# Block 0 of a fused convolution and two-layer MoE kernel: near and far steps in banks of their own, block 1's softmax moved to the opening

**Profile.** One profiled execution on the slowest core, in us unless ns is written; L12 is line 12 of the kernel. 1 busy time (PEld: TensorE's weight loads), 2 busy tenths in 40 slices (PEclk: granted clock), 3 DMA queues, 4 the chain that ended last, 5 costly groups with the idle time before them and its releaser, 6 DMA issues.

```text
span 1180.1 us, 26125 instructions
## 1 busy us (share of the span) xinstructions
PE 1174.9 (100%) x10389; PEld 1017.4 (86%) x10389; DVE 874.6 (74%) x1337; ACT 635.3 (54%) x1107; POOL 45.3 (4%) x42
## 2 busy tenths in 40 slices
PE   9999999999999999999999999999999999999998
PEld 7899998888888888888888888888888888888987
DVE  8898787868778686786867769677696776865565
ACT  6657456464563645536455463654636546364565
POOL 7340000000000000000000000000000000000000
PEclk9999999999999999999999999999999999999999
DMA  6312030110302102020020300203002030100000
GB/s 216 116 46 62 3 78 1 36 45 5 75 1 51 29 8 73 2 63 17 9 71 1 76 5 12 68 1 79 1 14 65 1 80 1 21 26 3 13 7 21
DMA packets 80129, 44.28 MB, mean 38 GB/s; under 512 B 54693, under 2 KB 70819, under 8 KB 79905
## 3 DMA queue, kind: packets, MB, share of 16 engines
q1 hardware_dynamic: 79888, 42.62, 14.0%
q10 hardware_dynamic: 144, 0.20, 0.0%
HBM read 30.99 MB, written 11.80 MB: 36 GB/s over the span
## 4 chain that ended last, share of the span: by engine, by line
PE 98%; DVE 1%; ACT 0%; DMA 0%; issue 0%; DVEq 0%
PE up_pair L1130 36%; PE acc L1145 25%; PE up_pair L1136 18%; PE acc L1152 16%; PE acc L1441 0%; PE acc L1448 0%; PE acc L1449 0%; PE acc L1442 0%; PE acc L1443 0%; PE acc L1130 0%; PE acc L1136 0%; DMA taps<-in_weight_gen_dram 0%; DVE sum_odd L818 0%; PE acc L1528 0%; ACT L734 0%; DVE prod_odd L818 0%
## 5 line engine op out<-in xcount | busy, mean ns | idle before, releaser
L1130 PE MATMUL up_pair<-in_hi,up_hi 64*128 64x512 f32 x1264 | 347.6, 387 | 0.2 <-DVE hidden L930 0.2
L1130 PE MATMUL up_pair<-in_lo,up_hi 64*128 64x512 f32 x1268 | 347.6, 386 | 0.0
L1130 PE MATMUL up_pair<-in_hi,up_lo 64*128 64x512 f32 x1268 | 347.6, 386 | 0.0
L1152 PE MATMUL acc<-hid_hi,dn_tail 64*128 64x512 f32 x862 | 332.9, 386 | 0.0
L1145 PE MATMUL acc<-hid_lo,dn_hi 64*128 64x512 f32 x862 | 332.9, 386 | 0.0
L1145 PE MATMUL acc<-hid_hi,dn_hi 64*128 64x512 f32 x862 | 332.8, 386 | 0.0
L1145 PE MATMUL acc<-hid_hi,dn_lo 64*128 64x512 f32 x862 | 332.8, 386 | 0.0
L1152 PE MATMUL acc<-hid_lo,dn_tail 64*128 64x512 f32 x862 | 332.8, 386 | 0.0
L938 DVE TENSOR_TENSOR hid_lo<-hidden,hid_hi 128x512 fp32r<-128x512 f32 x439 | 305.8, 697 | 2.3 <-ACT hid_hi L622 1.5
L933 DVE SCALAR_TENSOR_TENSOR hidden<-hidden,up_pair 128x512 f32<-128x512 f32 x250 | 171.6, 687 | 182.9 <-ACT hidden L615 182.6
L615 ACT ACTIVATE hidden<-up_pair,half_col 128x512 f32<-128x512 f32 x250 | 172.0, 688 | 208.3 <-DVE hid_lo L938 146.0
(11 more groups left out here) (176 smaller groups left out, 1437.2 us busy)
## 6 DMA issues: line engine op xcount, KB each, us to landing
window<-in_x_dram SPq DMA_DIRECT2D x24, 288.0 KB
window<-in_x_dram SPq DMA_DIRECT2D x15, 384.0 KB, 4.6
out_dram<-out_rows SPq DMA_DIRECT2D x360, 16.0 KB, 1.5
turned_dram<-in_turned SPq DMA_DIRECT2D x56, 96.0 KB, 3.8
out_main<-turned_dram SPq DMA_DIRECT2D x14, 256.0 KB, 2.9
in_tail<-turned_dram SPq DMA_DIRECT2D x28, 128.0 KB, 3.1
stage<-in_moe_w_out_dram SPq DMA_DIRECT2D x7, 384.0 KB, 3.9
taps<-in_weight_gen_dram SPq DMA_DIRECT2D x1, 1344.0 KB, 6.8
```

The source lines that it names most:

```text
L1130: return nc.tensor.matmul(dst[:, :], w[lane[half], col:col + P], a[lane[half], :], start=first and product == 0, stop=False)
L1152: return nc.tensor.matmul(acc[y][1], dn_tail[y][lane[half], k, :], a[lane[half], n % RING, :], start=half == HIGH and product == 0 and k == 0,
```

**Starting point.**

| quantity | before |
|---|---|
| median of 3 runs | 1182.11 us (1182.07 to 1182.21) |
| profiled execution | 1181.89 us, span 1180.1 us |
| PE busy | 1174.9 us (100%), 10389 matmuls |
| DVE busy | 874.6 us (74%) |
| ACT busy | 635.3 us (54%) |
| POOL busy | 45.3 us (4%) |
| mean granted TensorE clock | 0.999 of full speed |
| chain that ended last | PE 98%, DVE 1% |

**Task.**

```python
w = weight_gen - np.max(weight_gen, axis=-1, keepdims=True)      # (2, 4096, 8 heads, 7 taps)
w = np.exp(w)
w = w / (np.sum(w, axis=-1, keepdims=True) + 1e-09)
out = np.einsum('bshk,bskhg->bshg', w, x_unf)                    # x_unf: 7 shifted rows of x
x = out.reshape(B * S, D)
g = x @ w_gate
silu = g * (1.0 / (1.0 + np.exp(-g)))
x = (silu * (x @ w_val)) @ moe_w_out
h = x @ w_in
return (h * np.clip(h + 3.0, 0.0, 6.0) / 6.0) @ moe2_w_out
```

**Modification.** Block 0's steps 0 and 1 (near) and 2 and 3 (far) are summed in banks of their own (`acc_pair[1]` and `acc_pair[2]`), and the tails in `up_pair[1]`, instead of all main columns in one pair. The near part closes as soon as its last half product is there, and is split while the far part is still summed. The first two up tiles take near hi, near lo, far hi and far lo in turn and end with the products that need the low weights (product 1); tile 1 moves to `acc_pair[1]`, tile 2 to `up_pair[1]`. GpSimd forms its second product in two parts. Block 1's taps are loaded right behind block 0's; their maximum is taken by VectorE before block 0's normalisation, subtracted by GpSimd, and the exponential and the load of the Silu table run on ScalarE ahead of the weights.

```diff
@@ -207,8 +207,10 @@
 
         def gated_pair(i, n):
             if isinstance(i, int) and i < 2:
-                if n == 2:
+                if n == 2 - (i == 0):
                     return acc_pair[i + 1]
+                if (i, n) == (0, 2):
+                    return up_pair[1]
                 if (i == 0) == (n > 2):
...
@@ -331,9 +336,22 @@
 
         def main_banks(b):
 
-            return acc_pair[1 if b == 0 else 2][:, :, 0:STEPS * TAIL]
+            assert b > 0
+            return acc_pair[2][:, :, 0:STEPS * TAIL]
 
         tail_banks = acc_pair[2][halves[0], :, STEPS * TAIL:]
+
+        def main_part0(part):
+            return acc_pair[1 if part is near else 2][:, :, 0:P].rearrange("p h (b c) -> p h b c", c=P // 2)
+
+        def main_columns0(half, t):
+            banks = acc_pair[1 if t < near.stop else 2]
+            return banks[:, half, 0:P].rearrange("p (b t q) -> p b t q", t=STEPS // 2, q=SQ)[:, :, t % (STEPS // 2), :]
+
+        def part_by_lane(ap, part):
+            return ap.rearrange("p (h b c) -> p h b c", h=2, b=2)[:, :, :, part.start * SQ:part.stop * SQ]
+
+        tail_banks0 = up_pair[1][halves[0], :, 0:STEPS * TAIL]
 
         def columns_of(banks, half, t):
             return banks[:, half, :].rearrange("p (b t q) -> p b t q", t=STEPS, q=SQ)[:, :, t, :]
@@ -428,6 +446,8 @@
 
                 at = steps_of(0)
                 sp.dma_start(taps[:, 0:TAPS], taps_by_p[:, ROTATE * TAPS:(ROTATE + 1) * TAPS]).then_inc(s_taps0, 16)
+                sp.dma_start(taps[:, TAPS:2 * TAPS], taps_by_p[:, (ROTATE + 1) * TAPS:(ROTATE + 2) * TAPS]
+                             ).then_inc(s_taps_next, 16)
                 sp.dma_start(window[:, FIRST_ROWS * D:WIN * D], x_by_p[:, (at - HALO + FIRST_ROWS) * D:(at + STEPS) * D]
                              ).then_inc(s_window0, 16)
                 sp.dma_start(window[:, 0:FIRST_ROWS * D], x_by_p[:, (at - HALO) * D:(at - HALO + FIRST_ROWS) * D]
...
@@ -483,8 +503,6 @@
             load_window0()
             for q in range(2):
                 load_piece(q)
-            sp.dma_start(taps[:, TAPS:2 * TAPS], taps_by_p[:, (ROTATE + 1) * TAPS:(ROTATE + 2) * TAPS]
-                         ).then_inc(s_taps_next, 16)
             for q in range(2, OWN - 1):
                 load_piece(q)
...
@@ -536,11 +554,15 @@
             nc.gpsimd.affine_select(out=ident[:, :], in_=ident[:, :], compare_op=ALU.not_equal, fill=1.0,
                                     base=0, pattern=[[-1, P]], channel_multiplier=1).then_inc(s_const, 1)
 
-            def product0(j, dst):
-                return nc.gpsimd.tensor_tensor(dst[:, :].rearrange("p (c g) -> p c g", g=G),
-                                               window[:, j * D:(j + STEPS) * D].rearrange("p (c g) -> p c g", g=G),
-                                               pool_taps[:, :, j:j + 1].to_broadcast([P, HEADS, G]), ALU.mult)
-
+            def product0(j, dst, part=slice(0, STEPS)):
+                heads = slice(part.start * H, part.stop * H)
+                return nc.gpsimd.tensor_tensor(
+                    dst[:, :].rearrange("p (c g) -> p c g", g=G)[:, heads, :],
+                    window[:, j * D:(j + STEPS) * D].rearrange("p (c g) -> p c g", g=G)[:, heads, :],
+                    pool_taps[:, heads, j:j + 1].to_broadcast([P, heads.stop - heads.start, G]), ALU.mult)
+
+            pool.wait_ge(s_tap_max, 2)
+            shift_on(nc.gpsimd, HEADS, 2 * HEADS).then_inc(s_shifted, 1)
             pool.wait_ge(s_norm0, 2)
             nc.gpsimd.tensor_tensor(pool_taps, exps0,
                                     denom[:, :].unsqueeze(2).to_broadcast([P, HEADS, K]), ALU.mult).then_inc(s_pool_taps, 1)
@@ -548,7 +570,8 @@
             pool.wait_ge(s_window0, 16)
             product0(5, prod_even).then_inc(s_pool_set, 1)
             pool.wait_ge(s_halo0, 16)
-            product0(2, in_turned).then_inc(s_pool_set, 1)
+            for part in (near, far):
+                product0(2, in_turned, part).then_inc(s_pool_set, 1)
 
 
...
@@ -627,12 +650,14 @@
 
             def input0_hi_main():
                 act.wait_ge(s_in_main, 1)
-                for half, s in ((0, s_in0_half), (1, s_in1_hi)):
-                    nc.scalar.copy(by_lane(inp[1]["hi"][:, :])[:, half, :], main_banks(0)[:, half, :]).then_inc(s, 1)
-
-            def input0_hi_tail(half):
+                nc.scalar.copy(part_by_lane(inp[1]["hi"][:, :], near), main_part0(near)).then_inc(s_in0_half, 1)
+                act.wait_ge(s_in0_far, 1)
+                nc.scalar.copy(part_by_lane(inp[1]["hi"][:, :], far), main_part0(far)).then_inc(s_in1_hi, 1)
+
+            def input0_hi_tail():
                 act.wait_ge(s_in_banks, 1)
-                return nc.scalar.copy(by_lane(inp[1]["tail_hi"][halves[half], :]), tail_banks).then_inc(s_in0_tail, 1)
+                for half in halves:
+                    nc.scalar.copy(by_lane(inp[1]["tail_hi"][half, :]), tail_banks0).then_inc(s_in0_tail, 1)
 
             def input1_hi_main(b):
...
@@ -721,17 +746,14 @@
             nc.scalar.activation(warm[:, 0:1], half_col[:, :], ACT.Exp)
             act.wait_ge(s_shifted, 1)
             nc.scalar.activation(exps0, heads_all[:, 0:HEADS, :], ACT.Exp).then_inc(s_exp, 1)
-            for q in range(2):
-                weight_hi(q)
-            input0_hi_main()
-            input0_hi_tail(0)
-            weight_hi(2)
-            act.wait_ge(s_lo0_tail, 1)
-            input0_hi_tail(1)
-            weight_hi(3)
             act.wait_ge(s_shifted, 2)
             exponentials(TAPS, 2 * TAPS)
             nc.scalar.activation(warm[:, 1:2], half_col[:, :], ACT.Silu)
+            for q in range(3):
+                weight_hi(q)
+            input0_hi_main()
+            input0_hi_tail()
+            weight_hi(3)
             periods(act, period)
 
...
@@ -783,16 +805,6 @@
                     return nc.vector.reciprocal(denom[:, :], denom[:, :])
                 return nc.vector.tensor_tensor(w, w, denom[:, :].unsqueeze(2).to_broadcast([P, HEADS, K]), ALU.mult)
 
-            def shift_early1():
-
-                most = up_pair[1][:, :, SUMS + TAPS2:]
-                v = heads_all[:, HEADS:2 * HEADS, :].rearrange("p (a h) k -> p a h k", a=2)
-                dve.wait_ge(s_taps_next, 16)
-                nc.vector.tensor_reduce(most, v, AX_X, ALU.max).then_inc(s_tap_max, 1)
-                dve.wait_ge(s_tap_max, 2)
-                nc.vector.tensor_tensor(v, v, most.unsqueeze(3).to_broadcast([P, 2, HEADS // 2, K]), ALU.subtract
-                                        ).then_inc(s_shifted, 1)
-
             def shift_early2():
                 dve.wait_ge(s_taps_rest, 32)
...
@@ -808,7 +820,7 @@
                 dve.wait_ge(s_norm0, 1)
                 nc.vector.reciprocal(denom[:, :], denom[:, :]).then_inc(s_norm0, 1)
                 dve.wait_ge(s_norm0, 2)
-                zt = taps_in_banks(up_pair[1])
+                zt = up_pair[0][:, 1, 0:TAPS].rearrange("p (a h k) -> p a h k", a=2, k=K)
                 nc.vector.tensor_tensor(zt, exps0.rearrange("p (a h) k -> p a h k", a=2),
                                         denom[:, :].rearrange("p (a h) -> p a h", a=2).unsqueeze(3).to_broadcast(
...
@@ -939,11 +951,11 @@
                                         as_f32(hid_hi[:, n % RING, :]), ALU.subtract).then_inc(s_hid_lo, 1)
 
             def input0_lo_main():
-                for half, s in ((0, s_in0_half), (1, s_in1_hi)):
-                    dve.wait_ge(s, 1)
-                    last = nc.vector.tensor_tensor(by_lane(inp[1]["lo"][:, :])[:, half, :], main_banks(0)[:, half, :],
-                                                   by_lane(as_f32(inp[1]["hi"][:, :]))[:, half, :], ALU.subtract)
-                last.then_inc(s_in1_lo, 1)
+                for part, s_hi, s_lo in ((near, s_in0_half, s_lo0_near), (far, s_in1_hi, s_in1_lo)):
+                    dve.wait_ge(s_hi, 1)
+                    nc.vector.tensor_tensor(part_by_lane(inp[1]["lo"][:, :], part), main_part0(part),
+                                            part_by_lane(as_f32(inp[1]["hi"][:, :]), part),
+                                            ALU.subtract).then_inc(s_lo, 1)
 
             def input1_lo_main(b):
                 dve.wait_ge(s_in1_hi, 2 * b + 1)
@@ -951,10 +963,11 @@
                                         by_lane(as_f32(inp[1]["hi"][:, :])), ALU.subtract).then_inc(s_in1_lo, 1)
 
             def input0_lo_tail():
-                for k, (half, s) in enumerate(zip(halves, (s_lo0_tail, s_in1_lo))):
-                    dve.wait_ge(s_in0_tail, k + 1)
-                    nc.vector.tensor_tensor(by_lane(inp[1]["tail_lo"][half, :]), tail_banks,
-                                            by_lane(as_f32(inp[1]["tail_hi"][half, :])), ALU.subtract).then_inc(s, 1)
+                dve.wait_ge(s_in0_tail, 2)
+                for half in halves:
+                    last = nc.vector.tensor_tensor(by_lane(inp[1]["tail_lo"][half, :]), tail_banks0,
```

(159 more changed lines are left out.)

**Outcome.** The edit hardly moved the run time (+0.14%).

The changed kernel takes 1183.71 us (median of 22 runs, 1183.40 to 1184.41), the kernel before 1182.09 us (1181.97 to 1182.21) beside it: a ratio of 1.0014, 95% interval 1.0009 to 1.0020. It is 1.62 us slower; 1.1 us faster was forecast. The spread of its runs is 1.0 us, where that of the kernel before is 0.2 us. The profiled execution took 1183.53 us with a span of 1181.7 us and a granted clock of 1.0 of full speed, 1.6 us more than the span before.

The account below looks back on a forecast made before the run. TensorE was taken as the bound from 16.58 us, with fixed matmul work, so only the opening counts: 1.3 us less there, 0.2 taken off for late loads and semaphore waits, predicted 1181.0 us, range 1180.3 to 1181.8.

Parts of the forecast that it names:

- run without a wait: TensorE from 16.58 us, where the opening hands over: no recorded wait and fixed matmul work, so only the time before changes.
- strongest way to a slower time: Second taps land after 4.5 us, VectorE's products slip by 0.8 us, POOL's low weights slip behind: 1182.5 us; slower 0.02.
- The gain of the opening: TensorE before the fourth tile's begin: that point comes at 15.3 instead of 16.58 us, 1.3 us less.
- a deduction: 0.2 us taken off for taps 0.1 to 0.4 late, which push back window and weights, and for small semaphore waits.
- The first up: Opening: near half complete near 9.8 us, its 0.38 us rounding ends near 10.2 instead of 10.8; first up was at 10.94.
- 18 pairs without a gap: TensorE's first tiles: after some 3 pairs, the far remainder is there at about 11.2 us; 18 more pairs take 4.1 us.
- Exponential and table load: ScalarE in the opening: both, including the 1.28 us table load, lie in its idle time after block 0's exponent.
- the maximum fits VectorE's: Block 1's added maximum, about 0.4 us, fits VectorE's 0.53 us wait if the taps land by 3.7 us.
- near 15.1, in time: Tile 0 ends near 13.7 us, its Silu and product near 15.1, in time for the fourth tile's begin at 15.3.

**Why the prediction was wrong.**

**The main cause, which the sum left out.** The prediction took it that from the begin of tile 3 on TensorE would run without a wait, as before, and so it counted only what the opening gains. That step failed. The changed kernel moves tile 1 to the spare bank pair and tile 2 to the second up pair, and tile 4 uses this second up pair too. TensorE issues the begin of tile 4 directly behind the last matmul of tile 2, so it idles for Silu (0.60 us) and product (0.69 us) and the handovers between: 1.44 us in the trace. Counted from start to start the place costs about 1.7 us, since pairs otherwise start every 0.23 us, before the one ahead has ended; less the 0.16 us gained ahead of it that makes about 1.6 us, and 1.62 us were measured. Before, tile 2 had the spare pair, and tile 4 took over from tile 1, whose product ended at 18.05 us, 0.7 us before TensorE came to it. With the wait of tile 4 for tile 2's product put alone into the kernel before, which has no need of it, that kernel took 1183.72 us, 1.67 us more; the changed kernel takes 1.62 us more. With the rest of tile 3 issued between the two the changed kernel took 1182.69 us, 1.0 us less than without that edit. The diff showed it all: the map of tiles to pairs, and the edited wait (`n in ((3,) if i == 0 ...)`), which for tile 4 asks for the tile two back instead of three. The prediction put no price on either.

**Late loads do not carry it.** The prediction's strongest way to a slower time was a late load of the second taps. They came in time; block 1's maximum ran at 3.61 us, in VectorE's idle time. With block 1's softmax and its load put back to their old places the changed kernel still took 1183.48 us, 1.43 us more than before, with the same 1.44 us wait.

**The gain of the opening was 0.16 us where 1.3 us (1.1 after a deduction) was forecast.** Two terms were mis-sized.

- The first up was forecast at 10.2 us and came at 10.86 (before: 10.94). About half of the miss is the window's load: it is issued behind the second taps, and the first product waited for it until 5.82 us instead of starting at 5.51, which moves all of VectorE's products by 0.31 us. The other half is a step that the forecast left out. It let the first up start as soon as ScalarE had rounded the near part. With the softmax and its load put back that part was rounded at 10.32 us, but the program issues the transposes of the far part and of the tails ahead of the first up, and the last of these began at 10.33; the first up came at 10.52, 0.42 us sooner than before and not the 0.7 us (10.94 to 10.2) that were counted. The next matmul, which needs the near remainder, came 0.57 us after it, and by the begin of tile 3 0.29 us of the gain were left. The Trainium skill says in "DMA: Bandwidth & Descriptors", section "Queues, rings and completion order", that each of the DMA engines consumes a ring's descriptors in order; this trace fits that, as the window came at least 0.31 us later when 112 KB were put ahead of it.
- From the first up to the begin of tile 3, 5.56 us passed (before: 5.64), where 21 pairs at 0.23 us need 4.8 us and 5.1 us were forecast. The forecast took "18 pairs without a gap". In the trace near lo starts 0.37 us after near hi instead of 0.12 (VectorE begins this remainder at 10.75, when near hi is ready), and the start after it comes 0.22 us on instead of 0.12. Then the starts spread at two places where a matmul waits for one issued shortly before: 12.05 to 12.28 for a half pair that needs 0.12 and 12.28 to 12.62 for a pair that needs 0.23, and 13.56 to 13.89 for another pair. That is about 0.7 us in all, 0.3 us of it at these two places; the kernel before has one place of this kind. The new order has more, since it takes the two tiles in small portions.

**What was right, and what it was worth.** Exponential and table load do fit ScalarE's idle time (4.68 to 6.6 us), the Silu of tile 0 no longer waits for them, and the maximum fits VectorE's. But alone this gave 1182.01 us, no difference to the 1182.05 us of before: the late window costs 0.28 us at the first up, and 0.18 us of it are back by tile 3. The forecast had tile 0's Silu and product done "near 15.1, in time". With the softmax move alone the Silu was done at 15.27, and the product was made from 15.94 to 16.62, because VectorE was still on block 1's normalisation; the forecast left VectorE's queue out of this step. In the full changed kernel the product ended at 16.37 and the begin of tile 3 came at 16.42, right behind it. Nor did the new banks need the move: without it the table load ended at 14.69, before the last matmul of tile 0 had ended (14.83), and the Silu started at 14.89.

The two parts taken alone add up to 1.43 - 0.04 = 1.39 us of loss, against 1.62 us together. Of the 0.2 us between, 0.13 us stand at the begin of tile 3 already (16.42 against 16.29 with the softmax put back). That fits the late window, but no run separates it from the rest of the move.

**Why the loss is not made good later.** Behind tile 4 TensorE is the bound with no recorded wait, in both kernels. The begin of tile 4 is 1.48 us late, the first up of block 1 1.55 us, the whole kernel 1.62 us.

**What to carry to other kernels.**

When a change renames buffers, write down for every step who had the buffer last and how much work lies between the two in the consumer's own order; a spare buffer helps only at the step at which it breaks such a pair up, and moving it one tile forward put an idle time of 1.44 us there. An edited wait in a diff, here from three tiles back to two, is a statement on this distance and is to be priced before any gain. A part that is ready sooner helps only if its consumer has nothing issued ahead of it: here the transposes stood before the first up, and block 1's normalisation before tile 0's product. And a small load that is put ahead of a larger one on the start path costs what it delays, though it is itself in time.

**What the runs showed of the hardware.**

A matmul that waits for one issued just ahead of it costs more than its place in line: with the rest of tile 4 directly behind its begin, the next start came 0.46 us after the last and the following one 0.34 us after that, for 0.23 us each, so 0.34 us were lost, with no idle mark in the trace. The second part of it (0.34 us for 0.23) also stands behind waits for VectorE, as from 20.23 to 20.56 in the changed kernel. In the first ups two places of this kind cost about 0.3 us.

In three of these traces a small VectorE instruction ended only with the GpSimd instruction beside it. The same 128x32 `TENSOR_SCALAR` in block 1's normalisation took 1.02 us in the changed kernel and 0.18 us with the softmax put back. VectorE and GpSimd in the changed kernel:

```profile
13.70 1.02 DVE L803 TENSOR_SCALAR denom<-denom 128x32 f32<-128x32 f32 x1
```

```profile
13.40 1.28 POOL L583 TENSOR_TENSOR up_lo<-mid_main,up_hi 128x512 fp32r<-128x512 f32 x1
```

And VectorE with the softmax put back:

```profile
13.85 0.18 DVE L802 TENSOR_SCALAR denom<-denom 128x32 f32<-128x32 f32 x1
```

In the changed kernel it ends 0.04 us after GpSimd's instruction, and so it does in the kernel before (0.66 us long, until 14.92, GpSimd until 14.88) and with the softmax moved alone (0.88 us, until 15.21, GpSimd until 15.17). With the softmax put back GpSimd's instruction ended at 13.95, just after it began, and the next came at 14.10. In the kernel before the median of 15 is 0.17 us. No run was made to test this, but it bears on every estimate that puts such an instruction beside GpSimd's work.

The Trainium skill, "TensorE: Matmul & The Clock Gate", section "Single matmul latency", gives (398 + N)/2.4 ns for a single bf16 matmul on the full array at the full clock, by which one of 512 columns takes 379 ns (an estimate). Its section "Step-by-step: what each phase is for" has each matmul of a stream cost about N cycles, 0.21 us for 512 at 2.4 GHz (an estimate). The matmuls here are fp32 ones on 64 rows, and their starts fit both: 0.46 us from one to the next that waits for its end, 0.23 us in the stream. The 386 ns that the profile gives for one has a modelled end and is no check of this.

All eight PSUM banks are named in this kernel, in four pairs (two for ups, one for each layer's sums), and the last is busy with block 1's convolution from 15.14 us on, while tile 0's Silu runs; so there are three pairs for the first tiles, and no fourth to give tile 2. The Trainium skill, "PSUM — Partial Sum Buffer", section "Specifications (TRN2)", gives 8 banks of 512 fp32 values per partition, which the kernel's four pairs of 512 columns use up; no run here tests that limit. Whether another use of the three pairs would avoid the wait without making one elsewhere was not tried.
